# Last stage of a routed-expert kernel: three block sums kept in PSUM banks, a nested tail of row tiles, and an earlier first copy

### What does this kernel compute?

```
# x: 2304 x 512, w1: 4 x 512 x 1024, w2: 4 x 1024 x 512
p = domain_probs / (domain_probs.sum(-1, keepdims=True) + 1e-09)
out = 0
for e in range(4):
    h = np.maximum(x @ w1[e], 0.0)
    out += p[:, e:e + 1] * (h @ w2[e])
```

### Which lines change?

1. **Sums in banks.** DVE writes `three - bank4` into bank 4 (not `block_sums`) and `both + bank3` into bank 3, and `c22` into bank 2, except in steps 3, 5, 8, 15 and 16 (TURN_STEPS), whose `c22` stays in `block_sums`. ACT's relu and DVE's `low` read these banks. The running sums `both` and `three` in `block_sums` stay until then.
2. **A wait on PE.** Before the product S1*T1 into bank 3, `up(s)` waits for `hD_lo >= 4*s`, all four `low` calls of step s-1.
3. **First copy.** The copy of bank 0 becomes a function `first_copied(s)`. For step 0 it stands ahead of `w2_high(0, 1, 0)`; in the other steps where it was.
4. **Nested tail.** `tail_step(j)` on PE, ACT and DVE calls `tail_step(j + 1)` inside the branch for a real tile, so that with the first tile that doesn't exist all later tests and code loads are left out; their semaphore counts are made up in one place. On PE the load of the next code moves from ahead of the transposes of the hidden rows to behind them.

```diff
+        def empty(eng, code):
+            return eng.If(code // 16 % 2 < 1)
...
+        TURN_STEPS = (3, 5, 8, SOLO - 1, SOLO)
...
+        def block22(s):
+
+            return cs[:, 2, :] if isinstance(s, int) and s in TURN_STEPS else bank[2][:, 0:HALF]
...
             def tail_step(j):
+
                 g, u = divmod(j, UNROLL_B)
-                if j + 1 < TILES_B:
-                    codes[(u + 1) % 4] = load_code(pe, j + 1)
                 with real(pe, codes[u]):
                     h_turn(g, u)
                     if j + 1 < TILES_B:
+                        codes[(u + 1) % 4] = load_code(pe, j + 1)
                         with real(pe, codes[(u + 1) % 4]):
                             if j + 2 < TILES_B:
                                 x_turn(g + (u + 2) // 4, (u + 2) % 4)
                             up(g + (u + 1) // 4, (u + 1) % 4)
                         with pe.Else():
-                            if j + 2 < TILES_B:
-                                not_turned(j + 2)
+                            for i in range(j + 2, TILES_B):
+                                not_turned(i)
                             first_products()
+                        down(g, u)
+                        tail_step(j + 1)
                     else:
                         first_products()
-                    down(g, u)
-                if j + 2 < TILES_B:
-                    with pe.Else():
-                        not_turned(j + 2)
-                        if j == SURE_TILES:
-                            first_products()
+                        down(g, u)
...
-            for j in range(SURE_TILES, TILES_B):
-                tail_step(j)
-
+            with empty(pe, codes[0]):
+                for i in range(SURE_TILES + 2, TILES_B):
+                    not_turned(i)
+                first_products()
+            tail_step(SURE_TILES)
...
                 product(par, blk, S3, T3, bank[2]).then_inc(up_ps, 1)
+
+                if not (isinstance(s, int) and s == 0):
+                    pe.wait_ge(hD_lo, 4 * s)
                 product(par, blk, S1, T1, bank[3]).then_inc(up_ps, 1)
...
-            def h_hi_d(s, buf):
-
-                if not (isinstance(s, int) and s < 2):
-                    act.wait_ge(yD_ps, BT * s - BT)
+            def first_copied(s):
 
                 act.wait_ge(up_ps, 6 * s + 1)
                 if not (isinstance(s, int) and s == 0):
                     act.wait_ge(hD_lo, 4 * s)
                 act.copy(cs[:, 0, :], bank[0][:, 0:HALF]).then_inc(m1_ok, 1)
+
+            def h_hi_d(s, buf):
+
+                if not (isinstance(s, int) and s < 2):
+                    act.wait_ge(yD_ps, BT * s - BT)
+                if not (isinstance(s, int) and s == 0):
+                    first_copied(s)
                 act.wait_ge(cx, 5 * s + 3)
-                act.activation(hD[:, buf, 0, 1, HALF:BLOCK], cs[:, 2, :], ACT.Relu).then_inc(hD_hi, 1)
+                act.activation(hD[:, buf, 0, 1, HALF:BLOCK], block22(s), ACT.Relu).then_inc(hD_hi, 1)
...
-                act.activation(hD[:, buf, 0, 0, HALF:BLOCK], cs[:, 1, :], ACT.Relu).then_inc(hD_hi, 1)
+                act.activation(hD[:, buf, 0, 0, HALF:BLOCK], bank[4][:, 0:HALF], ACT.Relu).then_inc(hD_hi, 1)
...
-                act.activation(hD[:, buf, 0, 1, 0:HALF], cs[:, 0, :], ACT.Relu).then_inc(hD_hi, 1)
+                act.activation(hD[:, buf, 0, 1, 0:HALF], bank[3][:, 0:HALF], ACT.Relu).then_inc(hD_hi, 1)
...
             act.wait_ge(up_ps, 3)
+            first_copied(0)
             w2_high(0, 1, 0)
...
-                both, three, c22 = cs[:, 0, :], cs[:, 1, :], cs[:, 2, :]
+                both, three, c22 = cs[:, 0, :], cs[:, 1, :], block22(s)
...
-                dve.tensor_tensor(three, three, bank[4][:, 0:HALF], ALU.subtract).then_inc(cx, 1)
+                dve.tensor_tensor(bank[4][:, 0:HALF], three, bank[4][:, 0:HALF], ALU.subtract).then_inc(cx, 1)
...
-                dve.tensor_tensor(both, both, bank[3][:, 0:HALF], ALU.add).then_inc(cx, 1)
+                dve.tensor_tensor(bank[3][:, 0:HALF], both, bank[3][:, 0:HALF], ALU.add).then_inc(cx, 1)
...
-                low(buf, 0, HALF, three)
+                low(buf, 0, HALF, bank[4][:, 0:HALF])
...
-                low(buf, 1, 0, both)
+                low(buf, 1, 0, bank[3][:, 0:HALF])
```

More of the change, by code:

```diff
@@ L1272, in tail_step @@
                 g, u = divmod(j, UNROLL_B)
-                if j + 2 < TILES_B:
-                    codes[(u + 2) % 4] = load_code(act, j + 2)
+                with empty(act, codes[u]):
+                    y_store(*divmod(j - 1, UNROLL_B))
+                    for i in range(j, TILES_B):
+                        not_stored(i)
+                        if i + UNROLL_B < TILES_B:
+                            x_load(i // UNROLL_B + 1, i % UNROLL_B)
                 with real(act, codes[u]):
+                    if j + 2 < TILES_B:
+                        codes[(u + 2) % 4] = load_code(act, j + 2)
                     h_hi(g, u)
@@ L1283, in tail_step @@
                             relu(g + (u + 1) // 4, (u + 1) % 4)
-                with act.Else():
-                    if j == SURE_TILES:
-                        y_store(*divmod(j - 1, UNROLL_B))
-                    else:
[L1288 to L1293, removed]
+                        if j + UNROLL_B < TILES_B:
+                            x_load(g + 1, u)
+                        tail_step(j + 1)
+                    else:
+                        y_store(g, u)
             x_hi(0, 0)
@@ L1757, in tail_step @@
                 g, u = divmod(j, UNROLL_B)
-                if j + 2 < TILES_B:
-                    codes[(u + 2) % 4] = load_code(dve, j + 2)
+                with empty(dve, codes[u]):
+                    for i in range(j, TILES_B):
+                        dve.wait_ge(y_ok, i)
+                        dve.sem_inc(y_ok, 1)
                 with real(dve, codes[u]):
+                    if j + 2 < TILES_B:
+                        codes[(u + 2) % 4] = load_code(dve, j + 2)
                     h_lo(g, u)
@@ L1765, in tail_step @@
                     y_copy(g, u)
-                with dve.Else():
-                    dve.wait_ge(y_ok, j)
-                    dve.sem_inc(y_ok, 1)
+                    if j + 1 < TILES_B:
+                        tail_step(j + 1)
             x_lo(0, 1)
```

### What does the profiler show before the change?

The page is one execution under the profiler, slowest core; times in us unless marked ns, Lnnn a source line. Parts: engine busy times, 40 slices in busy tenths (PEclk is TensorE's granted clock), DMA queues, the critical chain, the costliest instruction groups (busy, mean ns, idle before and its releaser), DMA issues.

```text
span 1405.7 us, 21984 instructions
## 1 busy us (share of the span) xinstructions
PE 1346.4 (96%) x6985; PEld 1184.0 (84%) x6986; DVE 700.8 (50%) x1292; ACT 393.7 (28%) x736; POOL 693.6 (49%) x464
## 2 busy tenths in 40 slices
PE   5994999999999999998999999999999999999997
PEld 5993878888888888887789899898999899889986
DVE  5886321122222212315876775865555555655564
ACT  2561212122222221413344343422222222322210
POOL 1343688356382737696866786433332222233202
PEclk9996999999999999999999999999999999999999
DMA  9945275243232425213322322201110100001002
GB/s 265 293 181 195 77 250 165 67 134 104 98 134 75 164 72 190 85 55 104 99 82 75 106 90 90 90 30 31 40 51 30 30 30 30 30 30 39 6 0 90
DMA packets 63605, 133.72 MB, mean 95 GB/s; under 512 B 5496, under 2 KB 23048, under 8 KB 63448
## 3 DMA queue, kind: packets, MB, share of 16 engines
q1 hardware_dynamic: 43320, 84.69, 18.5%
q0 software_dynamic: 8272, 26.49, 5.8%
q10 hardware_dynamic: 11952, 21.76, 4.7%
HBM read 108.22 MB, written 30.74 MB: 99 GB/s over the span
## 4 chain that ended last, share of the span: by engine, by line
PE 89%; DVE 3%; issue 2%; DMA 1%; POOL 1%; ACT 1%; another core or an unknown queue 1%; SPq 0%; ACTq 0%; DVEq 0%; POOLq 0%
PE banks L1043 27%; PE banks L944 24%; PE banks L884 15%; PE banks L910 15%; PE banks L893 2%; POOL x_sorted L505 1%; PE banks L865 1%; PE banks L784 1%; PE banks L762 1%; DMA kv_half<-in_v 1%; DVE hD L1828 1%; PE banks L772 1%; PE banks L802 1%; PE banks L794 0%
## 5 line engine op out<-in xcount | busy, mean ns | idle before, releaser
L1043 PE MATMUL banks<-unit_w,hD 128*128 128x512 f32 x1728 | 404.7, 391 | 3.2 <-DVE acc L1871 2.6
L1043 PEld LDWEIGHTS banks<-unit_w,hD 128*128 128x128 f32 x1728 | 322.3, 188 | 72.8 <-DVE acc L1871 7.0
L944 PE MATMUL banks<-x_ops,unit_w_hi 128*128 128x384 f32 x1344 | 342.6, 335 | 7.8 <-issue 4.2
L944 PEld LDWEIGHTS banks<-x_ops,unit_w_hi 128*128 128x128 f32 x1344 | 243.2, 188 | 13.6 <-issue 7.4
L1871 DVE SCALAR_TENSOR_TENSOR acc<-banks,sorted_record,acc 128x512 f32<-128x512 f32 x270 | 200.3, 748 | 104.7 <-PE banks L1043 100.8
L884 PE MATMUL banks<-expert_w,xT 128*128 (+1 forms) x960 | 232.3, 398 | 1.5 <-DVE xT L1607 1.5
L538 POOL TENSOR_TENSOR unit_w_lo<-raw_weights,unit_w_hi 128x512 fp32r<-128x512 f32 (+1 forms) x60 | 62.8, 1068 | 337.9 <-ACT unit_w_hi L1372 337.9
L910 PE MATMUL banks<-expert_w,hT 128*128 (+1 forms) x960 | 224.9, 390 | 0.6 <-issue 0.6
L944 PE MATMUL banks<-x_ops,unit_w_lo 128*128 128x384 f32 x672 | 225.1, 335 | 0.0
L884 PEld LDWEIGHTS banks<-expert_w,xT 128*128 128x128 f32 x960 | 179.7, 191 | 38.7 <-issue 2.0
L910 PEld LDWEIGHTS banks<-expert_w,hT 128*128 128x128 f32 x960 | 180.0, 188 | 38.3 <-issue 1.1
(11 more groups left out here) (232 smaller groups left out, 1273.0 us busy)
## 6 DMA issues: line engine op xcount, KB each, us to landing
raw_weights<-in_w SPq DMA_DIRECT2D x32, 1024.0 KB
raw_weights<-in_w1b SPq DMA_DIRECT2D x32, 512.0 KB
raw_weights<-in_w2b SPq DMA_DIRECT2D x32, 512.0 KB, 3.4
x_rows<-x_sorted ACTq DMA_DIRECT2D x43, 256.0 KB
y_sorted<-y_rows ACTq DMA_DIRECT2D x40, 256.0 KB
qT<-in_q SPq DMA_DIRECT2D x3, 1152.0 KB, 19.6
kv_half<-in_k SPq DMA_DIRECT2D x5, 576.0 KB, 11.6
kv_half<-in_v SPq DMA_DIRECT2D x5, 576.0 KB, 11.3
```

Source lines behind the costliest of these rows:

```text
L944: mm = pe.matmul(dst[:, 0:HALF], (w1h, w1l)[st][par][:, b, c, :], x2o[blk][:, a, mv, c, :], start=(first and t == 0), stop=(t == 5), skip_ ...
L1043: mm = pe.matmul(bank[5 + t % 3][:, :], hD[:, buf, st, c, P * t:P * t + P], w2o[par][:, mv, D * c:D * c + D], start=(n == 0), stop=(n == 3 ...
```

### How long did it take before?

| | |
|---|---|
| median of 3 runs | 1407.44 us (1404.55 to 1409.35) |
| profiled execution | 1407.4 us, span 1405.7 us |
| PE busy | 1346.4 us (96% of the span) |
| DVE, ACT, POOL busy | 700.8, 393.7, 693.6 us |
| PE's first product of the last stage | 625.9 us from the span's start |
| mean granted TensorE clock | 0.988 |

### Did it help?

The edit saved 0.6% of the run time.

The changed kernel took 1398.5 us (median of 4 runs, 1397.5 to 1400.8) against 1407.6 before (4 runs): ratio 0.994, 95% interval 0.9926 to 0.9955. Forecast were 1401.2, in a range of 1398.2 to 1406.2. The direction and the mechanism were right, and the time is inside the range, but the gain is 9.1 us where 6.2 were forecast. The rest of this text is about whether the 9.1 are one thing. The traces say that they are not, and two further measurements of the same kernel gave 6.3 and 6.2. Their intervals (about 5 to 10 us) overlap that of the first (6.3 to 10.4), so the times alone would not have told; the traces do.

What follows compares the result with a forecast made beforehand. PE, busy 96% of the span, bounds the kernel, so only its waits can be won. Gains of 4.37 (`low` calls), 0.8 (first copy) and 1.0 (tail) make 6.2 us: 1407.4 to 1401.2 us, range 1398.2 to 1406.2.

Steps and rivals of the forecast that it cites:

- What bounds the kernel: Whole kernel: PE is busy 96% of the span, so an edit pays only where PE stands still; loop steps take 15.50 us.
- 1a, the `low` calls: Steps 1, 2 and 45: `low` calls reading banks stop stalling beside POOL; 0.85, 2.38 and 1.14 us, sum 4.37 us.
- stands until POOL is through: DVE instructions with two SBUF inputs: one that meets a POOL instruction waits for its end and runs then.
- 1b, writing banks: DVE's sums written to banks: price open, taken as nought; 0.2 us each would cost 1 us at step 0.
- 2, PE's wait: Ahead of PE's fourth product: cost nought, cover 6.8 us in the loop and 2 us at step 1; at most 0.5.
- 3, the first copy: Step 0 on ACT, copy ahead of the cast: up(1) starts 0.8 us earlier, bounds 0.47 and 0.95.
- 4, the tail: PE's 1.58 us gap ahead of the last stage's third product: fewer tests and loads save 1.0 us, bounds 0 and 1.58.
- The sum: Whole kernel: gains of 4.37, 0.8 and 1.0 us make 6.2 us, from 1407.4 to 1401.2 us.
- The rivals: Five alternatives: tail gives nothing, POOL blocks bank reads too, turn steps gain, turn steps lose, bank writes hold PE.
- That POOL blocks the new form as well: `low` calls reading banks: they stall beside POOL too, so 4.37 us stays lost and time is 1405.6 us; chance 0.10.
- The turn steps neither lost nor gained: Turn steps: better POOL phase gives up to 2.6 us, 1398.6, chance 0.06; or SBUF calls stall, up to 1413.2, chance 0.06.
- that rival: Steps 3, 5, 8, 15 and 16: remaining SBUF calls meet POOL, up to 2.4 us each, 1413.2 us for five; chance 0.06.

### Why was the prediction right, and where not?

- **What bounds the kernel.** Right. PE's standing still was all there was to win: periods in the loop are 15.50 before and after, and 17 us less DVE work bought 4.3 us.
- **1a, the `low` calls.** Right in size to 0.02 us at each of the three places, and shown by putting each part back. Of the 187 bank reads none took over 558 ns. That DVE is held by POOL where both its inputs are in SBUF is shown as far as this: with one input in a bank the same call beside the same POOL instruction isn't held. The prediction's "stands until POOL is through" is too simple: some calls stood through one POOL instruction, others through two and more. The prediction left out step 3, where the call on c22, which stays in SBUF, took 2.5 us before and 0.56 in the new phase; it was worth 0.27.
- **1b, writing banks.** I took nought between bounds. In the changed kernel (min/median/max):

```profile
L1860 DVE TENSOR_TENSOR banks<-banks,block_sums x43: 566/567/567, 636.5 to 1370.5; 128x384 f32<-128x384 f32 x43
L1860 DVE TENSOR_TENSOR block_sums<-banks,block_sums x5: 557/558/559, 675.4 to 889.7; 128x384 f32<-128x384 f32 x5
L1371 ACT ACTIVATE hD<-banks x48: 490/492/494, 639.2 to 1374.1; 128x384 fp32r<-128x384 f32 x48
L1843 DVE SCALAR_TENSOR_TENSOR hD<-banks,hD x187: 546/551/558, 637.6 to 1376.4; 128x384 fp32r<-128x384 f32 x187
```

  A write to a bank costs DVE 0.009 us more than one to SBUF, a relu read from a bank costs ACT 0.033 less than the 0.525 it took from `block_sums`, and `up` stays 7.30, so PE doesn't feel the 139 bank writes of the change. By the Trainium skill (VectorE: DVE Perf Modes, "The TRN2 errata") a `low` from a bank would take 0.065 us more, an estimate from its cycle counts; these rows, 551 ns against 552 in the earlier trace rows, don't agree.
- **2, PE's wait.** Right: no cost, and 3.1 us earlier it would still have none in the loop. What the prediction didn't know is that at step 1, where the cover is 2 us, a gap costs its own length and the clock's answer, and that a shift of the phase can lengthen a turn step (0.9 us at step 5).
- **3, the first copy.** Right: 0.82 and 0.83 us for 0.8. The two kernels with it alone and with all of the change agree.
- **4, the tail.** The direction was right, the term mis-sized: 0.55 and 0.67 us where I took 1.0. Two thirds of the tests went, and a third of the gap; so the gap doesn't follow the count of tests and loads. Which part of the remaining 1.03 us is the jump no run shows.
- **The sum.** 6.2 forecast; 6.0 by the steps, 6.3 and 6.2 by the two larger comparisons. That the sum is so close is in part luck: the tail's 0.45 too much and step 3's 0.27 left out work against each other. The first comparison's profile holds 2.5 us of the first stages' scatter; that its other three runs do too is likely but has no profile, and whether their low times are chance or belong to their chip is open. The measured 1398.5 is only 0.3 us inside the range, and it is there because the range had room for scatter.
- **The rivals.** None decided. That POOL blocks the new form as well could have been settled beforehand: 12 of the 48 calls that read a bank in the kernel before did overlap a POOL TENSOR_TENSOR, at 558 ns or less. The turn steps neither lost nor gained with the phase but for step 3 (36.97 and 36.91 us for steps 15 and 16). In two of the experiments a turn step did lose, by 0.8 and 0.9 us, so that rival was a real one.

### What carries over to other kernels?

When two engines get in each other's way over one memory, look at where the operands are, not at how long the instructions are: moving one of two inputs out of SBUF ended the stall at every call that was moved, while cutting POOL's instruction into eight ended two stalls, made one worse and brought a new one. Value such a stall by the period of the bottleneck engine, not by the stalled engine's time, and read it from start to start: the printed idle time leaves out the refill. And before a gain of a few microseconds is believed, see in the trace whether it lies where the code was changed.

### What did the runs show of the hardware that I hadn't expected?

- A gap of 2.27 us on PE was followed by 3.4 us at the 1.2 GHz level, and two of 2.85 by 3.4 and 6.8 us. Of the gaps of 1.84 us and less in the last stage of the twelve profiles none was. At step 1 it made a wait of 1.0 us cost 2.6.
- A DVE instruction that waits for POOL isn't always let in when POOL's next instruction is ready. It stood through two in a row in the kernel before (4.84 us) and again with c22 put back (4.80), and through nine in the one with the split (4.52), but through one only at two other places of that same trace (0.82 and 1.07). Where DVE had begun first, POOL's eight lost 0.7 us instead.
